# The first three slot-MLP weight slots: loaded by SyncE's queue in quarters across the third pass, in place of whole by GpSimd's queue at its start

### What is the reference?

```python
attn = softmax(where(0 <= i - j < 128, q @ k.T / 8 + slope_h * -|i - j|, -1e9)); x = attn @ v   # 4 x 8 heads, 576 x 64
p = probs / probs.sum(-1)
x = sum(p[:, e:e+1] * (relu(x @ w1[e]) @ w2[e]) for e in range(4))          # D 512, F 1024
logits = x @ phi                                                            # 2304 x 32 slots
slot_input = softmax(logits, axis=0).T @ x                                  # 8 experts x 4 slots
slot_out[e] = relu(slot_input[e] @ m2w1[e]) @ m2w2[e]                       # m2w1, m2w2: 16.8 MB each
out = softmax(logits, axis=1) @ slot_out
```

### Which lines change?

The three early slots become slices of one tensor. SyncE issues one quarter (one expert's 128 x 1024, 512 KB) of an early slot in each unit of the first three experts of the third pass, behind the unit's weight loads, and loads `phi` before the last expert. GpSimd issues none of these loads. TensorE waits for all of them at one place, ahead of the transposes after the third pass. In the third pass VectorE makes the low part of w2 at piece 10 in place of piece 11.

```diff
--- before.py
+++ after.py
@@ -196,7 +196,8 @@
             sb("logit_head", [P, 2, 1024])
             xTl = [sb(f"xTl{i}", [P, KD, 2 * P]) for i in range(2)]
         slot_logit = sb("slot_logit", [P, 4, 1024])
-        slot_early = [sb(f"slot_early{i}", [P, 4, 1024]) for i in range(EARLY)]
+        early = sb("early", [P, EARLY, 4, 1024])
+        slot_early = [early[:, i, :, :] for i in range(EARLY)]
         phi_sb = sb("phi_sb", [P, KD, NS])
         ones = sb("ones", [P, P])
         is_hi = sb("is_hi", [P, 1])
@@ -589,6 +590,22 @@
                 sp.wait_ge(s_pv, FROM + freed)
                 v_load(p, n, w)
 
+            def region_free():
+
+                sp.wait_ge(s_td, PASSES * KD * (ATT // 2) + DVE_MORE)
+                sp.wait_ge(s_pv, FROM + PASSES * STEPS)
+                sp.wait_ge(s_norm, FROM + PASSES * STEPS)
+                sp.wait_ge(s_oc, FROM + PASSES * KD * 2)
+                sp.wait_ge(s_xlod, x_split_before(PASSES)[1])
+                sp.wait_ge(s_xlop, x_split_before(PASSES)[2])
+
+            def early_quarter(e, u):
+
+                if u == 0:
+                    region_free()
+                sp.dma_start(early[:, bass.ds(e, 1), u, :].rearrange("p o n -> p (o n)"),
+                             m2w1[u].rearrange("(k p) n -> k p n", p=P)[e]).then_inc(s_pre, 16)
+
             def expert(p, e, last):
                 ap = p + 2 if last else p + 1
                 for u in range(NQ):
@@ -596,12 +613,16 @@
                         nxt = later(p, e, u, last, d)
                         if nxt is not None:
                             load(*nxt)
+                    if p + 1 == PASSES and not last:
+                        early_quarter(e, u)
                     if ap < PASSES and u % 2 == 0:
                         attention_loads(ap, KD * (p + 1) + e + 1, u // 2)
 
             for p in range(PASSES):
                 with sp.Fori(0, E - 1) as e:
                     expert(p, e, False)
+                if p + 1 == PASSES:
+                    sp.dma_start(phi_sb[:, :, :], phi.rearrange("(k p) s -> p k s", p=P)).then_inc(s_pre, 16)
                 expert(p, E - 1, True)
 
             for n in range(EARLY, len(GROUPS)):
@@ -800,17 +821,6 @@
                             hid_rest(*up, 2)
 
             for p in range(PASSES):
-                if p == PASSES - 1:
-
-                    pool.wait_ge(s_td, PASSES * KD * (ATT // 2) + DVE_MORE)
-                    pool.wait_ge(s_pv, FROM + PASSES * STEPS)
-                    pool.wait_ge(s_norm, FROM + PASSES * STEPS)
-                    pool.wait_ge(s_oc, FROM + PASSES * KD * 2)
-                    pool.wait_ge(s_xlod, x_split_before(PASSES)[1])
-                    pool.wait_ge(s_xlop, x_split_before(PASSES)[2])
-                    for n in range(EARLY):
-                        pool.dma_start(*group_load(n)).then_inc(s_ws[n], 16)
-                    pool.dma_start(phi_sb[:, :, :], phi.rearrange("(k p) s -> p k s", p=P)).then_inc(s_pre, 16)
                 with pool.Fori(0, E - 1) as e:
                     expert(p, e, False)
                 expert(p, E - 1, True)
@@ -1190,7 +1200,7 @@
                                 hid_rest(*up)
                             if j in (1, 3, 4, 5, 6):
                                 add_product(*up, (1, 3, 4, 5, 6).index(j))
-                        if up is not None and k == 11:
+                        if up is not None and k == (11 if p + 1 < PASSES else 10):
                             w2_rest(*up)
 
             for v in range(FIRST, LEAD):
@@ -1577,7 +1587,7 @@
                                        c_parts[:, 4 * g + i, :].bitcast(F32), ident[:, :])
                 ins.then_inc(s_ct, 1)
 
-            pe.wait_ge(s_pre, 16)
+            pe.wait_ge(s_pre, 16 * (4 * EARLY + 1))
             for t in range(NT):
                 x_transposes(t)
                 if t >= 3 and t % 2 == 1:
@@ -1614,7 +1624,8 @@
             pe.wait_ge(s_sTr, 2)
             for n in range(8):
                 _, r, k = GROUPS[n]
-                pe.wait_ge(s_ws[n], 16)
+                if n >= EARLY:
+                    pe.wait_ge(s_ws[n], 16)
                 for c in range(2):
                     for j in range(4):
                         ins = pe.matmul(ps_e1[c][32 * j:32 * j + 32, :], sTp[:, k, 4 * r + j, :],
```

### Where does the old version spend its time?

The page is one execution under the profiler, slowest core; times in us unless marked ns, Lnnn a source line. Parts: engine busy times, 40 slices in busy tenths (PEclk is TensorE's granted clock), DMA queues, the critical chain, the costliest instruction groups (busy, mean ns, idle before and its releaser), DMA issues.

```text
span 974.6 us, 18507 instructions
## 1 busy us (share of the span) xinstructions
PE 947.3 (97%) x6059; PEld 786.2 (81%) x6059; DVE 562.6 (58%) x1102; ACT 457.2 (47%) x996; POOL 638.6 (66%) x572
## 2 busy tenths in 40 slices
PE   8899999999999999999999999999999999999995
PEld 5587888888888888888888888888898988897532
DVE  6765555555565675565555555766565555555602
ACT  6754544554454574544444444544344434432312
POOL 5877667667678897666666677897857666651000
PEclk9999999999999999999999999999999999999998
DMA  9822232332232332332232221237212212137896
GB/s 285 255 69 69 91 98 79 90 102 74 90 109 69 91 106 73 91 108 69 90 115 61 90 86 44 67 96 278 82 61 68 71 58 86 44 132 277 347 391 235
DMA packets 86419, 116.90 MB, mean 120 GB/s; under 512 B 6224, under 2 KB 56912, under 8 KB 86368
## 3 DMA queue, kind: packets, MB, share of 16 engines
q1 hardware_dynamic: 84752, 109.89, 34.7%
q0 software_dynamic: 1616, 6.36, 1.7%
HBM read 111.51 MB, written 4.72 MB: 119 GB/s over the span
## 4 chain that ended last, share of the span: by engine, by line
PE 81%; POOL 9%; issue 3%; DVE 2%; ACT 1%; DVEq 0%; POOLq 0%; ACTq 0%
PE banks L1483 37%; PE banks L1464 31%; PE banks L1407 2%; PE banks L1357 2%; POOL xt L736 2%; POOL h_lo L726 2%; PE banks L1647 2%; PE banks L1620 1%; POOL ws_lo L706 1%; PE banks L1381 1%; POOL w_lo L706 1%; POOL xT_lo L742 1%; PE banks L1383 1%; PE banks L1545 1%; POOL pr L675 1%
## 5 line engine op out<-in xcount | busy, mean ns | idle before, releaser
L1168 DVE SCALAR_TENSOR_TENSOR acc<-banks,prob,acc 128x512 f32<-128x512 f32 x288 | 215.8, 749 | 193.6 <-PE banks L1483 193.4
L1483 PE MATMUL banks<-w_hi,h_hi 128*128 128x512 f32 x576 | 226.3, 393 | 2.7 <-POOL h_lo L726 1.7
L1483 PE MATMUL banks<-w_hi,h_lo 128*128 128x512 f32 x576 | 228.2, 396 | 0.0
L1483 PE MATMUL banks<-w_lo,h_hi 128*128 128x512 f32 x576 | 227.4, 395 | 0.0
L726 POOL TENSOR_TENSOR h_lo<-c,h_hi 128x384 fp32r<-128x384 f32 x141 | 146.2, 1053 | 117.6 <-ACT c L926 117.6
L924 ACT ACTIVATE h_hi<-c 128x384 fp32r<-128x384 f32 x141 | 73.2, 519 | 148.7 <-PE banks L1483 94.5
L706 POOL TENSOR_TENSOR ws_lo<-w_sum,ws_hi 128x1024 fp32r<-128x1024 f32 x47 | 114.4, 2435 | 41.6 <-ACT ws_hi L900 41.3
L1464 PE MATMUL banks<-xT_hi,ws_hi 128*128 128x384 f32 x376 | 128.5, 342 | 2.5 <-POOL ws_lo L706 1.8
L1483 PEld LDWEIGHTS banks<-w_hi,h_lo 128*128 128x128 f32 x576 | 107.9, 187 | 23.1
L1464 PE MATMUL banks<-xT_lo,ws_hi 128*128 128x384 f32 x376 | 126.4, 336 | 0.0
L1464 PE MATMUL banks<-xT_hi,ws_lo 128*128 128x384 f32 x376 | 126.1, 335 | 0.0
(11 more groups left out here) (190 smaller groups left out, 1583.4 us busy)
## 6 DMA issues: line engine op xcount, KB each, us to landing
w_raw<-w SPq DMA_DIRECT2D x96, 512.0 KB, 4.2
slot_w<-m2w SPq DMA_DIRECT2D x4, 2048.0 KB, 11.6
slot_early<-m2w POOLq DMA_DIRECT2D x3, 2048.0 KB, 12.4
slot_early<-m2w SPq DMA_DIRECT2D x3, 2048.0 KB, 12.1
v_a<-v_n SPq DMA_DIRECT2D x20, 256.0 KB, 5.4
v_b<-v_n SPq DMA_DIRECT2D x20, 256.0 KB, 5.5
q_a<-q_t SPq DMA_DIRECT2D x10, 288.0 KB, 4.7
k_a<-k_t SPq DMA_DIRECT2D x10, 288.0 KB, 5.6
```

The source lines that it names most:

```text
L1168: dve.scalar_tensor_tensor(acc[:, tile, :], ps_y[tt % 2][:, :], prob[:, tile, bass.ds(e, 1)], acc[:, tile, :], ALU.mult, ALU.add).then_inc ...
L1483: ins = pe.matmul(ps_y[tt % 2][:, :], hh[:, f, tt * P:(tt + 1) * P], wp[u % 2][:, f, :], start=m == 0, stop=m == 3 * FT - 1)
```

### What were the times without the change?

| what | value |
|---|---|
| median of 3 runs | 975.59 us (974.69 to 977.96) |
| profiled execution: its own time | 976.42 us |
| profiled execution: span | 974.6 us |
| PE (TensorE) busy | 947.3 us, 97% |
| POOL (GpSimd) busy | 638.6 us, 66% |
| DVE (VectorE) busy | 562.6 us, 58% |
| ACT (ScalarE) busy | 457.2 us, 47% |
| chain that ended last | PE 81%, POOL 9%, issue 3%, DVE 2%, ACT 1% |
| DMA queue of hardware_dynamic | 109.89 MB, 34.7% of 16 engines' span |
| DMA queue of software_dynamic | 6.36 MB, 1.7% |
| mean granted TensorE clock | 0.995 |

### What was predicted before the run?

The prediction took TensorE to bound the kernel where the change acts. It took about 0.9 us of gain (0.7 to 1.0 counted, nothing lost to VectorE's order) off 975.59 us, giving 974.7 us, range 972.8 to 976.6 us.

### What happened to the run time?

Change in run time: -0.19%.

| | before | after |
|---|---|---|
| median, 22 runs each | 976.83 us (974.59 to 978.39) | 974.69 us (972.76 to 976.55) |
| ratio after to before | | 0.9981 (95% interval 0.9973 to 0.9989) |
| profiled execution: own time, span | 976.42, 974.6 us | 976.16, 974.4 us |
| PE busy | 947.3 us | 948.5 us |
| POOL busy | 638.6 us | 633.1 us |

The change makes the kernel faster by 0.19%, or 1.9 us (0.0019 x 976.83; by the interval 1.1 to 2.6 us). The spans of the two profiled executions differ by only 0.2 us, though; the traces show why, and where the typical 1.9 us lie.

The account below looks back on a forecast made before the run.

Parts of the forecast that it names:

- VectorE's order: Third pass: w2's remainder (1.70 us) made before the last product's addition, ending it near 666.4 us, not 665.0; nothing lost.
- Where the change acts: Third pass: TensorE bounds it and idles only for late operands, so only TensorE idle time removed or added counts.
- GpSimd's wait for the weights: Third pass: GpSimd waits 5.8 us once for w_raw, mostly absorbed by slack; with spread quarters the transfer should delay nothing.
- TensorE's loss from the burst: Third pass: TensorE loses 0.13 us in 675 to 680 us and 0.61 us in 680 to 685; 0.7 to 1.0 gained.
- GpSimd's 2.42 us of issuing: Start of the third pass: GpSimd spends 2.42 us issuing three 2 MB loads, which the change takes away.
- The absolute time: Whole kernel: 975.59 us less about 0.9 us gives 974.7 us, within the scatter of the runs.
- The way to slower: Third pass: 1.4 us addition delay costs TensorE some 0.2 us in each of 12 units, about 978 us; slower by over 0.3%: 0.05.

### Why the time was right and the size of the gain was not

**The main cause.** The kernel became 1.9 us (1.1 to 2.6) faster chiefly because 6 MB of slot weights, asked for at once at the start of the third pass, no longer move while the weights of an expert unit are wanted. Before, the load asked for at 664.43 us landed after 10.0 us, and GpSimd waited 5.8 us and ScalarE 6.6 us for it; TensorE's second and third unit of the pass took 16.05 and 16.54 us in place of 15.64 us, 1.31 us in all. The trace shows two paths: in the second unit ScalarE, held by its wait, made `h_hi` of a tile 1.4 us late; in the third GpSimd, still behind, made `h_lo` of a tile beside a VectorE operation, in 2.00 us for 1.02 us, and TensorE waited for it. With GpSimd's burst cut to a quarter of its bytes and no other load changed (the slot MLP's first product is then left incomplete), those two units took 15.63 and 15.64 us and the kernel was 1.4 us (0.4 to 2.3) faster. The rest is 0.42 us at the pass's end, from VectorE's order: with that order alone the last unit's wait was 0.41 in place of 0.83 us, and with the loads alone it stayed 0.83 us.

**Where the change acts: right.** The prediction said that TensorE bounds the third pass and that only its idle time counts; that GpSimd's wait for the weights would go, and that slack had absorbed most of it. The 5.8 us wait became 0.5 us, and TensorE gained 1.31 us. ScalarE's wait of 6.6 us for the same load was not in the prediction, though the second unit's 0.41 us came through it.

**The term that was mis-sized: TensorE's loss from the burst.** It was put at 0.7 to 1.0 us, from the idle time of the matmul row, 0.13 and 0.61 us. Measured by the unit's length it was 0.41 and 0.90 us. The matmuls overlap in the trace: ahead of the third unit's wait they start every 0.17 to 0.18 us and are 0.33 us long, so a bubble in that row is smaller than the bubble in the work. The weight-load row of the same two 20 us windows lost 0.39 and 0.88 us against the changed kernel, 1.27 us together. The Trainium skill, Perfetto Trace Analysis, section Identifying the Most-Contended Engine, says that matmul busy time is not a good measure of how close TensorE is to its roofline, because pipelined instructions look smaller in the trace, and names LDWEIGHTS busy beside the share of peak FLOPs in its place. For these bubbles the trace agrees: 1.27 us by the weight-load row, 1.31 us by the lengths of the units, 0.74 us by the matmul row.

**The term that was missing: VectorE's order.** The prediction checked that making w2's low part one piece earlier costs TensorE nothing, and it does cost nothing: after, none of the pass's units that the starts of the weight loads measure is longer than 15.65 us. But it looked only for a cost. The wait for that low part in the last unit of the pass, 0.83 us of the weight-load row, was not looked up; half of it, 0.42 us, was the gain. So in place of the predicted 0.9 us the sum is 1.31 + 0.42 = 1.7 us.

**GpSimd's 2.42 us of issuing: named first, worth nothing.** With four small loads put back at that place in the changed kernel (3.16 us of issuing), it took 974.88 us against 974.69 us, and second and third unit stayed 15.64 us.

**The first unit is no gain of the change.** It was 15.97 us before and 15.63 us after. But it follows the clock at the boundary of the second and third pass: 15.96 and 16.00 us in two more profiles without the lower clock there (with small loads by GpSimd, and with the burst cut to a quarter), and 15.63 and 15.64 us in two more with it (with VectorE's order alone, and with the loads alone). These 0.3 us are a wait of TensorE of 0.37 us for VectorE's addition at 651.80 us, which is absent where the lower clock had set TensorE back; the unit across the boundary had lost 0.8 to 1.4 us to that clock.

**The absolute time: right, in part by luck.** 974.7 us was predicted and 974.69 us measured. The prediction took 0.9 us off a median of three runs, 975.59 us; the median of 22 runs of the same kernel is 976.83 us. The gain was 1.0 us larger than forecast (1.9 for 0.9 us) and the base was 1.2 us higher; that the two nearly cancelled is luck.

**The way to slower** was that the later addition costs 0.2 us in each unit. It didn't: VectorE's addition moved, and no unit of the pass became longer.

### What carries over to other kernels?

A large transfer that nobody needs soon still has a price if it runs beside a small one that is needed next: cut it into pieces, and put each behind the urgent load of its stage. Size such a loss by the distance between two fixed events of the stage (here the issue of a load that a product releases), or by the weight-load row, not by the idle time of the matmul row. When an operation moves earlier on an engine, look both for what it delays and for who waits for it, at the ends of loops above all.

### What did the runs show of the hardware?

A burst issued on ScalarE's own queue held that engine: the first 2 MB load took 3.63 us and a 64 KB load behind three of them 2.85 us, where a 2 MB load on SyncE's queue took 0.37 us near the end of the kernel (918.44 us in the trace before). It isn't ScalarE's queue alone: in the same trace two loads of 1 MB on SyncE's queue, at 932.32 and 935.49 us with other loads still moving, took 3.12 and 4.92 us to issue. On ScalarE the issues stood ahead of a copy that TensorE waited for. Why an issue takes so long was not tried.

At the boundary of the second and third pass the lower clock came in three of seven profiles, after the same pause: TensorE's weight loads sat idle for 2.10 us before 633.97 us in the trace before, and the clock stayed at 1.00; for 2.10 us before 634.41 us in the trace after, and 0.50 followed. What decides between them stays open.

One operation of VectorE, the low part of w2 (128x1024), took 1.22 us in one unit and 2.42 us in another in the trace before. The timeline of VectorE, and then the row of GpSimd beside the longer one:

```profile
680.98 2.42 DVE L1140 TENSOR_TENSOR w_lo<-w_raw,w_hi 128x1024 fp32r<-128x1024 f32 x1
...
697.52 1.22 DVE L1140 TENSOR_TENSOR w_lo<-w_raw,w_hi 128x1024 fp32r<-128x1024 f32 x1
```

```profile
679.90 2.42 POOL L706 TENSOR_TENSOR ws_lo<-w_sum,ws_hi 128x1024 fp32r<-128x1024 f32 x1
```

At 680.98 us GpSimd was in the middle of an operation of the same kind, until 682.3 us; from 697.5 to 699.3 us it did nothing. The Trainium skill, SBUF — State Buffer, section SBUF: two separate sides, says that a VectorE operation with two inputs in SBUF and a GpSimd operation that reads SBUF take a shared pair of ports in turn. The trace agrees: the 1.2 us that the operation took longer are about what GpSimd's had left (1.3 us). GpSimd's `h_lo`, shown in the section on the result, was held in its turn: it began at 682.27 us and ended at 684.27 us, 0.87 us after VectorE's operation. With that operation moved one piece earlier and the burst kept, VectorE's took 3.43 us, 2.2 us longer, where GpSimd's had 2.35 us left, and `h_lo` took 1.98 us. This cost TensorE time: its product began 0.13 and 0.14 us after the end of `h_lo`. By estimate, `h_lo` in its usual 1.02 us would have ended at 683.3 us, about 1 us sooner, so nearly all of the third unit's 0.90 us came through this collision, which GpSimd's lateness brought about. No run tried it apart.
